# Order of down products and place of the token block sums in a fused attention and expert kernel

## The edit

Three edits. (1) A loaded item's six down pieces are three output chunks kc times two halves of the hidden blocks (half 0: h blocks 0 and 1, half 1: 2 and 3). They were ordered chunk by chunk, and are now half by half; VectorE's list takes its additions later accordingly. (2) `quad_down` did part 0 of the first token block, then parts 1 and 2 of it, then parts 1 and 2 of the second block, then part 0 of that; now each block has parts 1 and 2 first, then part 0. (3) The eight token block sums (20 VectorE operations, 8 low parts, 16 casts) were made in pairs behind items 0 to 3; now two sums are made ahead of the first wait, four more stand around the first `weighted` calls and the rest behind items 0 and 1, with the last low part behind item 3; ScalarE's casts follow in the same order.

```diff
+        T_CASTS = {0: (2,), 1: (3, 4, 5), 2: (6,), 4: (7,)}
...
-                    kc, half = i // 2, i % 2
+                    kc, half = i % KC, i // KC
...
                 def quad_down(s):
 
-                    for i in range(KC):
-                        piece_ready(s, i)
-                        piece_products(s, i, (0,), True, False)
-                    for i in range(KC):
-                        piece_products(s, i, (1, 2), False, True).then_inc(pe_m2, 1)
-                    for i in range(KC, 2 * KC):
-                        piece_ready(s, i)
-                        piece_products(s, i, (1, 2), True, False)
-                    for i in range(KC, 2 * KC):
-                        piece_products(s, i, (0,), False, True).then_inc(pe_m2, 1)
+                    for t in range(2):
+                        group = range(KC * t, KC * (t + 1))
+                        for i in group:
+                            piece_ready(s, i)
+                            piece_products(s, i, (1, 2), True, False)
+                        for i in group:
+                            piece_products(s, i, (0,), False, True).then_inc(pe_m2, 1)
...
                 for n in AFTER_ROUTING:
                     early(n)
+                def token_sum(n):
...
+                token_sum(0)
+                token_sum(1)
...
-                    if 1 <= s <= T_SUMS // 2:
-                        token_sum(2 * s - 2)
-                        token_sum(2 * s - 1)
+                    for n in T_CASTS.get(s, ()):
+                        token_sum(n)
...
+                token_sum(0)
+                token_sum(1)
                 for n in range(RING):
                     dve.wait_ge(st_h[n], 16 * len(range(n, EARLY, RING)))
+                token_low(0)
+                token_low(1)
+                token_sum(2)
+                token_sum(3)
                 for f in range(FC):
                     weighted(0, f)
+                token_low(2)
+                token_sum(4)
...
                     elif after == "quad":
                         quad_out(s + 1, 0)
                         quad_weighted(s + 1, 0)
-                        add(s, 0)
                         running_sum(s + 1, 0)
                         quad_out(s + 1, 1)
                         running_sum(s + 1, 1)
                         quad_weighted(s + 1, 1)
                         quad_out(s + 1, 2)
                         quad_weighted(s + 1, 2)
-                        add(s, 1)
+                        add(s, 0)
                         quad_out(s + 1, 3)
                         quad_weighted(s + 1, 3)
+                        add(s, 1)
                         add(s, 2)
...
-                    if 1 <= s <= T_SUMS // 2:
-                        token_low(2 * s - 2)
-                        token_low(2 * s - 1)
-                    if s < T_SUMS // 2:
-                        token_sum(2 * s)
-                        token_sum(2 * s + 1)
+                    if s == 0:
+                        token_low(3)
+                        token_sum(5)
+                        token_low(4)
+                        token_sum(6)
+                    elif s == 1:
+                        token_low(5)
+                        token_sum(7)
+                        token_low(6)
+                    elif s == 3:
+                        token_low(7)
```

More of the change, by code:

```diff
@@ L1838, in _ @@
                     early(n)
+                def token_sum(n):
+                    act.wait_ge(dve_tsum, T_OPS[n + 1])
+                    act.wait_ge(pe_e, EARLY)
+                    if n % 4 == 3:
+                        act.wait_ge(pe_m1, FC * (2 if n == 3 else 4))
+                    act.copy(t_place(0, n), t_raw[n % 2]).then_inc(act_tsum, 1)
+                    act.copy(t_place(2, n), t_raw[n % 2]).then_inc(act_tsum, 1)
+                token_sum(0)
+                token_sum(1)
                 def gated_high(n):
@@ L1907, in weights_of @@
                         high2(hn)
[L1909 to L1916, removed]
                 def next_high(s, b):
```

## The program it belongs to

```python
def _moe_ref(x, w_gate, w1, w2):
    ...
    for e in range(E):
        h = np.maximum(x @ w1[e], 0.0)
        ye = h @ w2[e]
        out += P[:, e:e + 1] * ye
    return out

def _moe2_ref(x, w_in, w_out):
    h = x @ w_in
    g = h * (1.0 / (1.0 + np.exp(-1.702 * h)))
    return g @ w_out
```

## Baseline

| | |
|---|---|
| median of 3 runs | 2309.39 us (2309.31 to 2309.67) |
| profiled execution, its own time | 2309.76 us |
| its span in the trace | 2308.0 us |
| TensorE busy | 2230.8 us, 97% |
| VectorE, ScalarE, GpSimd busy | 1401.6 us (61%), 1107.3 us (48%), 1435.1 us (62%) |
| granted TensorE clock, mean | 0.993 |

### One profiled run, no edit

One profiled execution on the slowest core, in us unless ns is written; L12 is line 12 of the kernel. 1 busy time (PEld: TensorE's weight loads), 2 busy tenths in 40 slices (PEclk: granted clock), 3 DMA queues, 4 the chain that ended last, 5 costly groups with the idle time before them and its releaser, 6 DMA issues. The chain is left out here.

```text
span 2308.0 us, 40030 instructions
## 1 busy us (share of the span) xinstructions
PE 2230.8 (97%) x14609; PEld 1349.7 (58%) x14823; DVE 1401.6 (61%) x2619; ACT 1107.3 (48%) x2175; POOL 1435.1 (62%) x1493
## 2 busy tenths in 40 slices
PE   6899999999998999999999999999999999999999
PEld 4777777776554555555555555555555555555555
DVE  5987777774347666666666667676666664332332
ACT  4565556555444444444444444444444456434433
POOL 6777676762256776767677767666776666434332
PEclk9999999999999999999999999999999999999999
DMA  3133333332532122312221322322131310000001
GB/s 112 52 121 128 120 113 127 110 117 92 176 78 78 55 83 52 86 50 77 58 73 65 77 60 56 83 55 83 56 83 51 87 46 14 15 27 14 14 21 62
DMA packets 129457, 168.87 MB, mean 73 GB/s; under 512 B 6960, under 2 KB 72944, under 8 KB 129264
## 3 DMA queue, kind: packets, MB, share of 16 engines
q1 hardware_dynamic: 129264, 166.30, 24.4%
HBM read 127.91 MB, written 38.37 MB: 72 GB/s over the span
## 5 line engine op out<-in xcount | busy, mean ns | idle before, releaser
L1462 POOL TENSOR_TENSOR h_lo<-h_out,h_hi 128x512 bf16<-128x512 f32 x480 | 621.1, 1299 | 499.6 <-ACT h_hi L1846 494.9
L1846 ACT CAST h_hi<-h_out 128x512 fp32r<-128x512 f32 x480 | 297.7, 620 | 645.0 <-DVE h_out L2018 427.6
L1702 PE MATMUL bank<-h_hi,w_hi 128*128 128x512 f32 x1080 | 352.3, 446 | 0.0
L1702 PE MATMUL bank<-h_lo,w_hi 128*128 128x512 bf16 x1051 | 316.1, 380 | 11.2 <-POOL h_lo L1462 9.3
L1702 PE MATMUL bank<-h,w_lo 128*128 128x512 bf16 x1060 | 317.2, 379 | 1.3
L2068 DVE TENSOR_TENSOR x_sum<-x_sum,bank 128x512 f32<-128x512 f32 x306 | 205.7, 684 | 166.2 <-PE bank L1702 116.5
L1847 ACT CAST h<-h_out 128x512 bf16<-128x512 f32 x480 | 295.9, 616 | 0.0
L1702 PEld LDWEIGHTS bank<-h_hi,w_hi 128*128 128x128 f32 x1080 | 199.3, 189 | 74.9 <-DVE x_sum L2068 8.9
L2008 DVE TENSOR_TENSOR bank<-post,bank 128x512 f32<-128x512 f32 x180 | 124.5, 691 | 150.6 <-PE bank L1634 58.2
L696 ACT CAST xx<-bank 128x512 f16<-128x512 f32 x240 | 135.7, 591 | 126.2 <-PE bank L481 125.2
L2068 DVE TENSOR_TENSOR x_last<-x_last,bank 128x512 f32<-128x512 f32 x198 | 131.7, 684 | 96.2 <-PE bank L1702 71.2
(11 more groups left out here) (213 smaller groups left out, 4691.2 us busy)
## 6 DMA issues: line engine op xcount, KB each, us to landing
w_raw<-in_moe_w SPq DMA_DIRECT2D x51, 768.0 KB, 4.6
h_early<-h_out SPq DMA_DIRECT2D x128, 256.0 KB, 2.4
h_raw<-h_early SPq DMA_DIRECT2D x32, 1024.0 KB, 6.3
w_raw<-route_dram SPq DMA_DIRECT2D x96, 256.0 KB, 7.0
kq_t<-in_kq_rows SPq DMA_DIRECT2D x48, 256.0 KB, 2.8
kv<-in_kv_cols SPq DMA_DIRECT2D x24, 384.0 KB, 3.7
w_raw<-in_moe_w_in SPq DMA_DIRECT2D x4, 768.0 KB, 4.6
w_raw<-in_moe_w_out SPq DMA_DIRECT2D x4, 768.0 KB, 4.5
```

Source lines behind the costliest of these rows:

```text
L1462: pool.tensor_tensor(h_lo[:, s % 2, f, :], gated[:, n % 2, :], h_hi[:, s % 2, f, :].bitcast(F32), ALU.subtract).then_inc(pool_lo, 1)
L1702: m = pe.matmul(bank[:, 4 + kc, :], w, g_in, start=begins and (n, f) == (parts[0], pieces[0][0]), stop=ends and final)
L1846: act.copy(h_hi[:, s % 2, f, :], gated[:, n % 2, :]).then_inc(act_h, 1)
```

## On the chip

The edit saved 1.4% of the run time.

| | before | after |
|---|---|---|
| median | 2309.35 us (4 runs, 2307.92 to 2309.67) | 2275.66 us (4 runs, 2273.91 to 2277.09) |
| span in the trace | 2308.0 us | 2275.0 us |
| TensorE busy | 2230.8 us (97%) | 2213.9 us (97%) |
| mean granted clock | 0.993 | 0.997 |

The ratio is 0.9855, with a 95% interval of 0.9838 to 0.9872: 33.7 us faster, within the range given (2274 to 2290 us), at its fast end.

The account below looks back on a forecast made before the run. TensorE, busy 97% of the span, was taken as the bound, so only its own losses count. Terms of 15, 4 and 8 us summed to 27, from 2309.4 to 2282 us, range 2274 to 2290.

Parts of the forecast that it names:

- Loaded items' pieces: Loaded items' down pieces: the second no longer needs h blocks 2 and 3, removing 29 waits for GpSimd's low parts, 15 us.
- Quads' own down products: Quads' own down products: two-byte ones first give VectorE's additions twice the room; 7.7 us gained, 3.6 given back, net 4.
- the gross gain: Quads' own down products: 0.26 us lost in each of 30 to waits for VectorE's additions, 7.7 us to gain.
- the deduction: Quads' second group starts only 0.93 us after its bank is done: about 0.12 us each, 3.6 us given back.
- Token block sums: First half: without token sums VectorE starts item 4's h near 700 instead of 706.35; net 8 us gained.
- The large wait of 9.45 us: First half, item 4's h: TensorE's 9.45 us wait for VectorE shrinks to about 3.
- The slow products behind that wait: Behind TensorE's 9.45 us wait: products taking 1.49 us per three instead of 0.81 mostly go, 2 us gained.
- The price of the earlier sums: Ahead of item 0's h: four casts' worth of sums free its banks 2 to 3 us later, about 2 given back.
- A wait of 1.8 us for ScalarE: First quad: a 1.8 us wait goes too, counted within the token sums' net 8 us.
- The way to the slower side: Sums stall second up stage, second groups stall 0.7 us (21 more), loaded waits only move; ends near 2315; slower 0.03.

## Review

### Why the time fell by 34 us and not by 27

The main cause of the measured outcome is that TensorE, which is busy 97% of the span, lost small waits for other engines in three places. The forecast was 27 us and the measured gain 33.7. In the traces before and after, the first pieces of the loaded items account for 15.3 us, the quads' own down products for 7.0, the first half with the token block sums for 10.5, and a higher granted clock behind one wait near the end for 1.7. From these 34.5 us the 1.6 us go off that the expert stage started later.

Each of the edits alone makes the kernel faster: 13.8 us by the order of a loaded item's down pieces, 13.4 us by the order of a quad's own down products, 10.2 us by moving the token block sums. They sum to 37.4 us, while all together gave 33.7, because the first two share some of the same waits.

**Loaded items' pieces: right in mechanism, and in size.** The forecast was 15 us, from 29 waits for GpSimd's low parts, because the second down piece no longer needs the later h blocks. Alone, the new order shortened the groups of quads and loaded items by 14.7 us (1184.40 to 1169.71) and left no wait for the low parts, early or late. Moving only VectorE's additions changed nothing (ratio 1.0002). In the trace the cost alternated between two groups, as the kernel before shows it by the first product of the quad behind each loaded item:

```profile
965.43 0.63 PE L1629 MATMUL bank<-x_early,w_hi 128*128 128x512 f32 x2
...
1005.09 0.63 PE L1629 MATMUL bank<-x_late,w_hi 128*128 128x512 f32 x2
...
1044.19 0.63 PE L1629 MATMUL bank<-x_early,w_hi 128*128 128x512 f32 x2
```

A group took 39.66 us from an `x_early` row to the next `x_late` row, and 39.10 from `x_late` to `x_early`. After the change there is next to no alternation:

```profile
991.27 0.63 PE L1630 MATMUL bank<-x_late,w_hi 128*128 128x512 f32 x2
...
1029.90 0.62 PE L1630 MATMUL bank<-x_early,w_hi 128*128 128x512 f32 x2
...
1068.47 0.63 PE L1630 MATMUL bank<-x_late,w_hi 128*128 128x512 f32 x2
```

That is 38.57 us from `x_early` to `x_late` and 38.63 from `x_late` to `x_early`, so the two kinds of group gained 1.09 and 0.47 us: 0.24 each for the quad's own products, and 0.85 and 0.23 for the loaded item's pieces. The 14 dear and 15 cheap places make 15.3 us.

**Quads' own down products: the gross gain right, the deduction wrong, and two effects unseen.** The prediction counted 7.7 us gained because VectorE's additions get more room, and 3.6 given back, 4 net. The gain was 0.24 us in each of 29 quads and 0.04 in the last, 7.0 us, and nothing was given back. The step that failed is the estimate that the second group would start 0.12 us before VectorE had emptied its bank. In the trace after, that place reads:

```profile
1024.30 1.34 PEld L1703 LDWEIGHTS bank<-h_hi,w_hi 128*128 128x128 f32 x6
1025.91 0.12 PEld L1703 LDWEIGHTS bank<-h_lo,w_hi 128*128 128x128 bf16 x2 [0.28 <-DVE x_last L2068]
```

The load shows 0.28 us of idle put down to VectorE, yet no product came late. The two-byte pair before the run starts at 1024.08 and needs 0.43 us, six four-byte products at 0.233 need 1.40, and that is 1025.91. The addition ended at just that time (1025.86). The same 0.27 or 0.28 us stands before other first two-byte loads behind four-byte products, put down there to "issue" (64.7 us in 240 cases at another line of the kernel after). So this idle on the weight loads is their normal spacing and no loss.

With the first group chunk by chunk and still four-byte first, the kernel took 2301.01 us against 2308.05, and the quad's own products 9.13 us against 9.12 with two-byte first. So the mechanism, room for VectorE's additions, is confirmed against the other reading, that a four-byte start costs.

The first effect that the prediction did not see is on the loaded item behind the quad. With the first group's additions ending 0.24 us later relative to the next quad, GpSimd's subtractions came later too, and VectorE's last h of the loaded item no longer began together with one of them: in every second group it was 1.81 us long before and 0.83 after, and in the others 0.86 and 1.12. Alone, this edit cut the waits for the low parts from 24.5 to 19.7 us, and the kernel to 2294.69 us. In the whole change these 4.8 us are not gained twice, since the order of the pieces removes those waits anyway: 14.7 + 13.4 - 4.8 = 23.3 us, beside the 24.1 measured. The durations follow the overlap with GpSimd in all 29 places, but no run takes GpSimd's work away, so that it is the cause is argued and not isolated. The Trainium skill's page "SBUF — State Buffer", section "Who interferes with whom", says that a VectorE instruction with two SBUF inputs contends with a GpSimd one that reads SBUF, and that the order of issue decides which of the two blocks. The trace agrees on the contention, with 1.81 us where the two began within 0.02 us of each other and 0.83 us where GpSimd began 0.25 us behind; such small distances do not tell which was issued first.

The second unseen effect is on the clock. Near the end of the stage TensorE waits 1.80 us for ScalarE, before and after. Behind that wait the granted clock was 0.50 for 3.2 us in the kernel before and 1.00 in the kernel after, which is worth 1.7 us. In seven traces of seven kernels it fell to 0.50 to 0.54 in the four with the old first group of the quads and not in the three with a changed one; why, the runs leave open.

**Token block sums: right in mechanism, 2.5 us too small.** The forecast was 8 us net. The first half got 10.5 us shorter (8.8 to 9.7 against the other kernels that keep the old place, which took 83.6 to 84.5 us there), and 10.2 us in the timing of this edit alone. The terms of the 8 were further off than their sum, as misses on either side cancelled in part.

- The large wait of 9.45 us, in which VectorE's token sums held up item 4's h, was to shrink to 3 and shrank to 0.92. One of 0.74 us came new, at item 2's down products.
- The slow products behind that wait cost a little more than the 2 us given: from the second product to the first quad product it was 10.12 us before (719.87 to 729.99) and 7.71 after (713.34 to 721.05), 2.4 less. The granted clock shows it, in the windows of the kernel before (busy us and count of each engine, then the clock):

```profile
710.00:720.00 10.00, 0.56 (x3) 0.26 (x3) 9.22 (x12) 5.07 (x10) 6.21 (x5) 0.72 0.10 26
720.00:725.00 5.00, 5.00 (x13) 1.73 (x13) 2.96 (x4) 3.22 (x6) 2.68 (x3) 0.53 0.00 0
725.00:730.00 5.00, 5.00 (x25) 3.34 (x23) 3.98 (x4) 2.28 (x4) 5.00 (x5) 1.00 0.00 0
```

TensorE stood nearly still in the first, worked at about the lower of its two levels (1.2 of 2.4 GHz) in the second and at the full one in the third; in the kernel after, each window from 704 to 721 us shows 1.00. The Trainium skill's page "TensorE: Matmul & The Clock Gate", section "Wait — 56ns, not 53.3ns?", gives a start-to-start time of 426.7 ns for 512 columns at the lower level and 215.7 ns at the upper; the trace agrees, with four products in 1.70 us (721.15 to 722.85) and two in 0.43.

- The price of the earlier sums, put at 2 us, was 1.17 us of waits at the second up stage (0.92 and 0.25). That delay took the place of a wait of 1.26 us at the next down products, where GpSimd's subtractions had come late because GpSimd waited for a weight transfer. From the first up product to those down products it was 17.40 us before and 17.71 after, so only 0.3 us were given back. Summed up, TensorE's losses in the first half were 1.26 + 0.39 + 9.45 + 2.4 = 13.5 us before and 0.92 + 0.25 + 0.74 + 0.92 = 2.8 after, and the difference of 10.7 is close to the 10.5 of the stretch.
- A wait of 1.8 us for ScalarE was placed in the first quad and counted as gained. That was plainly wrong: it stands near the last quad, up to 1894 us before and up to 1863 us after, and it is as long in both kernels.

**The way to the slower side did not open.** It asked that the loaded pieces move their wait to the later halves and that the second groups stall by 0.7 us more. No such wait is in the trace after.

### What to carry to other kernels

Where one engine is the bound at 97%, order each stretch of its list so that what comes last from another engine is asked for last, and leave at least the other engine's turn (here an addition of 0.69 us and about 0.2 us ahead of it) between a bank's last product and its next first one. Judge a wait by how far apart products start, against an undisturbed stretch of the same kinds, and not by the idle shown on weight loads. When two edits may remove the same wait, run each alone: here they took 14.7 and 13.4 us off one stretch alone, and 24.1 together.

### What the hardware showed that was not expected

Reordering four-byte and two-byte products had no price of its own. In a block of 40 products (a quad's own and the four ahead of them) the chunk-by-chunk order switches between the kinds six times and the two-byte-first order four times, and the block took 9.13 us beside 9.12. Four-byte products came 0.233 us apart and two-byte ones 0.216, in whatever order they stood. And the same VectorE operation on 128x512 elements took from 0.68 to 1.84 us in the kernel before, so that an engine at 61% of its time can still set the last wait of the bound one.
